# Gate's u in seven products, with the way back's weights resident and gate's v through the weight ring

**Profiler page.** One profiled execution on the slowest core, in us unless ns is written; L12 is line 12 of the kernel. 1 busy time (PEld: TensorE's weight loads), 2 busy tenths in 40 slices (PEclk: granted clock), 3 DMA queues, 4 the chain that ended last, 5 costly groups with the idle time before them and its releaser, 6 DMA issues.

```text
span 714.0 us, 15843 instructions
## 1 busy us (share of the span) xinstructions
PE 689.5 (97%) x6600; PEld 646.3 (91%) x6600; DVE 467.6 (65%) x675; ACT 315.7 (44%) x462; POOL 217.5 (30%) x254
## 2 busy tenths in 40 slices
PE   3898999999999999999999999999999999999998
PEld 3677888898989899999998999989999899998998
DVE  3569546676454655465587868777697767977475
ACT  3558437886655467553442513134141341313400
POOL 1899101125354235527650211110211202022010
PEclk9789999999999999999999999999999999999999
DMA  8976145555763775369968677742768328591082
GB/s 335 327 252 230 46 151 192 196 170 177 238 221 105 252 260 165 115 210 323 400 243 322 264 288 248 258 171 76 274 215 274 126 88 318 182 319 57 18 298 88
DMA packets 57325, 151.56 MB, mean 212 GB/s; under 512 B 5424, under 2 KB 36912, under 8 KB 52784
## 3 DMA queue, kind: packets, MB, share of 16 engines
q1 hardware_dynamic: 43296, 79.90, 32.4%
q0 software_dynamic: 13968, 70.79, 27.9%
HBM read 113.58 MB, written 37.09 MB: 211 GB/s over the span
## 4 chain that ended last, share of the span: by engine, by line
PE 89%; ACT 4%; DVE 3%; issue 3%; DMA 1%; DVEq 0%; ACTq 0%
PE ps L947 16%; PE ps L948 16%; PE ps L949 16%; PE ps L835 8%; PE ps L837 8%; PE ps L836 8%; PE ps L823 4%; PE ps L825 3%; PE ps L824 3%; PE ps L797 2%; PE ps L773 2%; PE ps L783 1%; PE ps L808 1%; DVE zf L1165 1%; DVE z_l L1174 1%
## 5 line engine op out<-in xcount | busy, mean ns | idle before, releaser
L835 PE MATMUL ps<-tok_h,z_h 128*128 128x384 f32 x384 | 133.3, 347 | 3.3 <-DVE z_l L1174 3.0
L837 PE MATMUL ps<-tok_h,z_l 128*128 128x384 f32 x384 | 129.7, 338 | 0.0
L836 PE MATMUL ps<-tok_l,z_h 128*128 128x384 f32 x384 | 129.3, 337 | 0.0
L835 PEld LDWEIGHTS ps<-tok_h,z_h 128*128 128x128 f32 x384 | 72.6, 189 | 6.5 <-issue 3.3
L836 PEld LDWEIGHTS ps<-tok_l,z_h 128*128 128x128 f32 x384 | 72.6, 189 | 0.5
L837 PEld LDWEIGHTS ps<-tok_h,z_l 128*128 128x128 f32 x384 | 72.6, 189 | 0.0
L734 POOL DMA_DIRECT2D ring_w<-sg_dram x28 | 15.0, 537 | 145.5 <-PE ps L949 121.4
L949 PE MATMUL ps<-ring_w,v_op_l 128*128 128x384 f32 x168 | 56.1, 334 | 0.0
L947 PE MATMUL ps<-ring_w,v_op_h 128*128 128x384 f32 x168 | 56.1, 334 | 0.0
L948 PE MATMUL ps<-ring_w,v_op_h 128*128 128x384 f32 x168 | 56.1, 334 | 0.0
L656 POOL TENSOR_TENSOR xT_l<-xT_f,xT_h 128x512 fp32r<-128x512 f32 x17 | 21.9, 1290 | 95.5 <-ACT xT_f L1597 77.9
(11 more groups left out here) (167 smaller groups left out, 1762.5 us busy)
## 6 DMA issues: line engine op xcount, KB each, us to landing
ring_w<-sg_dram POOLq DMA_DIRECT2D x28, 1152.0 KB, 5.4
a_qk<-in_qk SPq DMA_DIRECT2D x24, 768.0 KB, 5.4
a_v<-in_v SPq DMA_DIRECT2D x24, 520.0 KB, 6.1
ring_w<-ch_dram POOLq DMA_DIRECT2D x21, 512.0 KB, 4.3
ring_w<-wo_dram POOLq DMA_DIRECT2D x16, 512.0 KB, 4.6
sg_dram<-ring_w SPq DMA_DIRECT2D x21, 384.0 KB, 7.8
u_o<-xT_dram SPq DMA_DIRECT2D x32, 192.0 KB, 3.7
uT_dram<-u_o SPq DMA_DIRECT2D x32, 192.0 KB, 4.0
```

The source lines that it names most:

```text
L835: nc.tensor.matmul(o, z_h[:, s, d], tk_h[:, w], start=(s == 0), stop=False)
L836: nc.tensor.matmul(o, z_h[:, s, d], tk_l[:, w], start=False, stop=False)
L837: last = nc.tensor.matmul(o, z_l[:, s, d], tk_h[:, w], start=False, stop=(s == 2 * TILES - 1))
```

**Starting point.**

| what | before |
| --- | --- |
| median of three runs | 716.82 us |
| profiled execution: its own time, its span | 715.82 us, 714.0 us |
| TensorE (PE) busy | 689.5 us, 97% |
| VectorE (DVE) busy | 467.6 us, 65% |
| ScalarE (ACT) busy | 315.7 us, 44% |
| GpSimd (POOL) busy | 217.5 us, 30% |
| mean granted TensorE clock | 0.986 |
| chain that ended last: PE, ACT, DVE, issue | 89%, 4%, 3%, 3% |
| the chain's lines L947, L948, L949 (`multiply`) | 16% each |
| DMA | 151.56 MB, mean 212 GB/s |

**Computes.**

```python
u = x + y                                   # x: attention's output, y: the token mix
x2 = u + np.maximum(u @ w_ch, 0.0)          # channel product
h = x2 @ w_in                               # 512 -> 1024
h = 0.5 * h * (1.0 + np.tanh(c * (h + 0.044715 * h ** 3)))
u, v = (h[..., :d_ff // 2], h[..., d_ff // 2:])
v_n = (v - mu) / np.sqrt(var + 1e-06) * g_ln          # mu, var over v's row
v_s = np.einsum('ts,bsd->btd', w_sg, v_n) + b_sg[None, :, None]
gated = u * v_s
return x2 + gated @ w_out                   # the way back
```

**Modification.** Gate's u (WU) is computed as seven products like CH and SG. Its weights are combined by GpSimd while the rows are prepared (`WU_ROWS`, `add_term`), and the activations are combined per batch on VectorE (`add_x`, `low_xs`) and ScalarE (`high_xs`). WV's and WU's weights now come through the ring in each batch; WV's first two rows are set aside in `wv_aside` for the first batch. The weights of the way back stay on chip in `wo_w`. Four of the seven products of each such stage (6, 7, 4 and 3) accumulate onto the PSUM bank of an earlier one, with a copy by ScalarE taken between (`copy_sum`), so that VectorE adds three times (`add_up`) where it added seven times. The normalisation of v moves from VectorE to ScalarE (`normalise_v`), with a small VectorE operation (`mean_v`) in front. The order of the seven products has 5 ahead of 4.

```diff
-    ROWS = DC + DC + FC
+    WU_ROWS = ((6, ((1, 1), (-1, 2), (-1, 3), (1, 0))), (2, ((1, 2), (1, 3), (-1, 0))), (4, ((1, 2), (1, 3))),
+               (3, ((1, 0), (-1, 2))), (0, ((1, 0),)), (1, ((1, 1),)), (5, ((1, 3),)))
+    ROWS = 7 + DC + FC
-    ORDER = (1, 2, 6, 7, 4, 5, 3)
+    ORDER = (1, 2, 6, 7, 5, 4, 3)
+    ADDED = (6, 7, 4, 3)
-    CH, WV, WU, SG, WO, BATCH = 0, 7, 13, 21, 28, 36
+    CH, WV, WU, SG, WO, BATCH = 0, 14, 20, 34, 48, 56
+    CH_PAIRS = (0, 4, 2)
+    WU_PAIRS = (2, 6, 4)
+    SG_PAIRS = (0, 4, 6)
+    PAIR_OF = {1: 0, 6: 0, 7: 0, 4: 0, 2: 1, 5: 2, 3: 2}
-    FIRST_ROW_AT = NT - ROWS
+    ROW_TILES = (3, 2, 1, 1, 1, 1, 1, 1, 0, 1, 1, 1, 1, 1, 1)
...
+            def add_term(c, k):
+                pool.wait_ge(row_loaded, 16 * row_pieces(c, k))
...
+                nc.gpsimd.tensor_tensor(row_f, row_f, row_term, ALU.add if sign > 0 else ALU.subtract)\
+                    .then_inc(row_sum, 1)
...
-            for n in range(LAST_X + 1, FIRST_ROW_AT):
-                split_xT(n)
+            pool.wait_ge(tok_split, GATE - THETAS)
             load_row(0)
+            n = LAST_X + 1
             for c in range(ROWS):
-                split_xT(FIRST_ROW_AT + c)
+                tiles = ROW_TILES[c]
+                for k in range(1, max(terms_of(c), tiles + 1)):
+                    if k <= tiles:
+                        split_xT(n)
+                        n += 1
+                    if k < terms_of(c):
+                        add_term(c, k)
                 split_row(c)
                 if c + 1 < ROWS:
                     load_row(c + 1)
...
+            def load_wu(b, i, first=False):
+                pool.wait_ge(mm_done, b * BATCH + (CH + 2 * (i + 4) if i < 4 else WU))
...
+                nc.gpsimd.dma_start((ring_w[:, WU_PLACE[i], 0:2 * WCH]), wu_dram[i]).then_inc(wu_loaded[i], 16)
...
                 for i in range(TILES):
                     power(b, i)
-                load_sg(b, 4)
-                load_sg(b, 5)
-                load_sg(b, 6)
-                for k in range(FC):
-                    load_wo(b, k)
+                for i in range(4, 7):
+                    load_wu(b, i)
+                for i in range(7):
+                    load_sg(b, i)
...
-            def seven(ready, terms, n, free):
+            def seven(pairs, ready, terms, n, free):
                 for i, p in enumerate(ORDER):
                     ready(i)
-                    free(i)
                     for m in range(2):
-                        last = multiply(ps[:, SEVEN_BANKS[i] + m, 0:TH], terms(i, m), n)
-                    last.then_inc(mm_done, 1)
+                        free(p, m)
+                        multiply(ps[:, pairs[PAIR_OF[p]] + m, 0:TH], terms(i, m), n, onto=p in ADDED)\
+                            .then_inc(mm_done, 1)
...
-                    multiply(ps[:, U_BANKS[r], 0:TH], u_terms(), DC).then_inc(mm_done, 1)
+                seven(WU_PAIRS, wu_ready, lambda i, m: small_terms(WU_PLACE[i], X_OF[ORDER[i]], m), 2, wu_free)
...
+                low_xs(4)
                 add_v(0)
+                add_v(1)
+                add_up(WU, WU_PAIRS, hu_at, wu_copied, wu_added, 2, 2, C11)
+                add_v(2)
+                low_v(0)
+                add_up(WU, WU_PAIRS, hu_at, wu_copied, wu_added, 5, 6, C22)
+                add_v(3)
                 low_v(1)
-                add_v(1)
-                add_v(2)
                 low_v(2)
-                add_v(3)
-                for i in range(3, 7):
-                    low_v(i)
+                low_v(3)
+                low_v(4)
+                add_up(WU, WU_PAIRS, hu_at, wu_copied, wu_added, 3, 4, C12)
+                low_v(5)
+                low_v(6)
...
+                def normalise_v(i):
+                    act.wait_ge(shiftv_ready, b * TILES + i + 1)
+                    nc.scalar.activation(v_f[:, i, :], v_g[:, i % 3, :], ACT.Identity, bias=shift_v[:, i % 2, 0:1],
+                                         scale=rstd[:, i % 2, 0:1]).then_inc(vf_ready, 1)
```

More of the change, by code:

```diff
@@ L149, in build @@
     x_op = [pair(f"x_op{i}", 2, X_AT + 8 * QUARTER * i) for i in range(4)]
-    WU_AT = X_AT + 8 * QUARTER * 4
-    wu_w = at("wu_w", [P, 2, DC, HALF], F32R, WU_AT)
-    assert WU_AT + 16384 <= Z_AT
+    XS_AT = X_AT + 8 * QUARTER * 4
+    xs_op = [pair(f"xs_op{i}", 2, XS_AT + 8 * QUARTER * i) for i in range(4)]
+    assert XS_AT + 8 * QUARTER * 4 <= Z_AT
     sums = at("sums", [P, 4, QUARTER], F32, Z_AT)
@@ new lines, in row_to, with row_pieces, row_sums @@
+    def row_to(c, part):
+        cols = slice(part * WCH, (part + 1) * WCH)
+        if c < 7:
+            return wu_dram[WU_ROWS[c][0], :, cols]
+        return wv_dram[c - 7, :, cols] if c < 7 + DC else wo_dram[:, part, c - 7 - DC, :]
+    def row_pieces(c, k):
+        return sum(terms_of(i) for i in range(c)) + k + 1
+    def row_sums(c, k):
+        return sum(terms_of(i) - 1 for i in range(c)) + k
+    ORDER = (1, 2, 6, 7, 5, 4, 3)
+    ADDED = (6, 7, 4, 3)
+    AT = {p: i for i, p in enumerate(ORDER)}
@@ L693, in _ @@
                     load_row(c + 1)
+            assert n == NT
             def make_low(j):
@@ L740, in batch @@
             def batch(b, first=False, last=False):
+                for k in range(2 if first else 0, DC):
+                    load_wv(b, k, first)
+                for i in range(4):
+                    load_wu(b, i, first)
                 if first:
[L743 to L746, removed]
+                    nc.gpsimd.dma_start(wo_w[:, 0, :, :], wo_dram[:, 0]).then_inc(wo_loaded, 16)
@@ L943, in _, with multiply @@
                         transpose_x(n)
-            def multiply(o, terms, n):
+            def multiply(o, terms, n, onto=False):
                 for k, (sh, sl, mh, ml) in enumerate(terms):
-                    nc.tensor.matmul(o, sh, mh, start=(k == 0), stop=False)
-                    nc.tensor.matmul(o, sh, ml, start=False, stop=False)
-                    last = nc.tensor.matmul(o, sl, mh, start=False, stop=(k == n - 1))
+                    nc.tensor.matmul(o, sh, mh, start=(k == 0 and not onto), stop=False, skip_group_check=onto)
+                    nc.tensor.matmul(o, sh, ml, start=False, stop=False, skip_group_check=onto)
+                    last = nc.tensor.matmul(o, sl, mh, start=False, stop=(k == n - 1), skip_group_check=onto)
                 return last
@@ L982, in ch_ready, with ch_free @@
                     pe.wait_ge(u_low, b * 7 + i + 1)
[L984 to L993, removed]
+                def ch_free(p, m):
+                    if p in (6, 7, 4):
+                        pe.wait_ge(ch_copied, b * 6 + 2 * (6, 7, 4).index(p) + m + 1)
+                    elif p == 3:
+                        pe.wait_ge(ch_added, b * 3 + 2)
+                    elif m == 0 and not first:
+                        pe.wait_ge(o_ready, b * REGIONS - {1: 2, 2: 4, 5: 6}[p])
+                    elif m == 0:
+                        pe.wait_ge(*{1: (shift_ready, NT), 2: (rest_b, NT), 5: (x_ready, NT)}[p])
+                        if p == 2:
                             pe.wait_ge(xT_split, NT)
-                seven(ch_ready, lambda i, m: small_terms(CH_PLACE[i], u_op[i], m), 2, ch_free)
+                seven(CH_PAIRS, ch_ready, lambda i, m: small_terms(CH_PLACE[i], u_op[i], m), 2, ch_free)
                 if first:
-                    pe.wait_ge(wv_loaded, 16)
+                    pe.wait_ge(u_ready, NR)
+                else:
+                    pe.wait_ge(o_ready, b * REGIONS)
                 for i in range(TILES):
@@ new lines, in v_terms @@
+                            if first and k < 2:
+                                h, l = wv_aside[:, k, 0:HALF], wv_aside[:, k, HALF:]
+                            else:
+                                place = (WV_PLACE_FIRST if first else WV_PLACE)[k]
+                                h, l = place_h(place, HALF), place_l(place, HALF)
+                            yield x_op[d][0][:, j % 2, q], x_op[d][1][:, j % 2, q], h, l
+                    if i == 2:
+                        pe.wait_ge(ch_added, b * 3 + 1)
+                    elif i == 4:
+                        pe.wait_ge(x2_ready, b * 4 + 3)
@@ new lines, in batch, with wu_ready, wu_free @@
+                    multiply(ps[:, V_BANKS[i], :], v_terms(), DC).then_inc(mm_done, 1)
+                X_OF = {1: x_op[0], 2: x_op[2], 3: x_op[1], 6: xs_op[1], 7: xs_op[2], 5: xs_op[0], 4: xs_op[3]}
+                def wu_ready(i):
+                    pe.wait_ge(wu_loaded[i], b * 16 + 16)
+                    if ORDER[i] in XS_ORDER:
+                        pe.wait_ge(xs_low, b * 4 + XS_ORDER.index(ORDER[i]) + 1)
+                def wu_free(p, m):
+                    if p in (6, 7, 4):
+                        pe.wait_ge(wu_copied, b * 6 + 2 * (6, 7, 4).index(p) + m + 1)
+                    elif p == 3:
+                        pe.wait_ge(wu_added, b * 3 + 2)
+                    elif p == 1 and m == 0:
```

(166 more changed lines are left out.)

250 lines of the change are left out of this document (137 added, 113 removed).

**After the run.** The kernel now needs 1.0% more time.

The changed kernel takes 722.93 us (median of four runs, 720.94 to 724.88); the kernel before, beside it, 716.08 us (715.24 to 717.04). The ratio is 1.0101, with a 95% interval of 1.0082 to 1.012: slower by 6.9 us. The profiled execution took 721.45 us, its span is 719.6 us, against 714.0 us before.

What follows compares the result with a forecast made beforehand. The prediction took TensorE to bound the kernel where the change acts. From 716.8 us it took 8.3 us for fewer matmuls and added 1.2 us for hand-overs: 709.7 us, range 706.5 to 716.5.

Steps and rivals of the forecast that it cites:

- The saving, 12 matmuls in four batches at 0.173 us, 8.3 us: Gate's u: seven products of twelve matmuls (84) replace eight regions of twelve (96) per batch, saving 8.3 us on TensorE.
- Most loads have a stage's lead: DMA queue: some 3.5 MB more a batch at 0.49 to 0.77 share, most loads a stage ahead; no time counted.
- The hand-overs, about 0.3 us a batch: Tight waits around gate's v, gate's u and the sequence product: about 0.3 us a batch, 1.2 us in all.
- the later quarter for gate's v: Gate's v needs the quarter that product 4, second last, completes; part of the 0.3 us a batch.
- the u loads behind the sixth power: The last three loads of gate's u wait behind the sixth power; part of the 0.3 us a batch.
- the second bank pair: The sequence product's second bank pair waits for gate's u's last addition, behind five low parts; part of 0.3 us a batch.
- VectorE is about level: VectorE, per batch: loses eight additions and six normalisations, gains three additions, four sums and four low parts; about no net change.
- It fits barely; I count nothing for it: GpSimd's early rows: one holds the queue some 8 us, against a tile each 10 us or so; no time counted.
- The strongest way to slower: Early rows idle TensorE some 2 us for each of five tiles, gate's hand-overs cost 1 us a batch: near 722 us.

**Why the prediction was wrong.**

The forecast was 709.7 us, faster with a chance of 0.77; the change measured 722.93 us, 1% slower than before. The main cause is that the sequence product's loads came too close together for the DMA: with half their bytes (but for the first four loads), and nothing else changed, the kernel took 714.98 us, 7.9 us less.

**The saving, 12 matmuls in four batches at 0.173 us, 8.3 us: right.** Gate's u went from 16.67 to 14.59 us in each batch. With eleven of these matmuls left out of the kernel before, it took 708.96 us, 7.3 us less.

**"Most loads have a stage's lead": this is the step that failed.** The prediction compared an average DMA share, 0.49 to 0.77, with 3.5 MB more a batch, and did not ask when the loads could be issued. Keeping the ring busy with gate's v and gate's u takes away the places into which four of the seven sequence loads used to be issued 32.6 us or more ahead. All seven, 8.3 MB, were now issued within 20 us, which would be about 410 GB/s even without the other loads; the DMA ran at 370 to 380 GB/s at a share of 0.97 to 1.02, a load took 9.1 us instead of 5.4, and the fifth product stood in three of four batches. The stages lasted 26.2, 23.0, 24.0 and 21.84 us instead of 21.84 to 21.96: 7.6 us. Cutting the traffic of gate's v and u to an eighth in the later batches brought the second and third to 22.6 and 22.1 us. The late place alone does not stop TensorE: the fourth batch issues its loads as late, with less traffic beside them, and did not stop. No run gave the sequence loads their early places back.

**The hand-overs, about 0.3 us a batch: mis-sized by not looking at the first batch.** In the later batches none of the hand-overs that it named (the later quarter for gate's v, the u loads behind the sixth power, the second bank pair) cost anything: channel product and gate's v kept their 14.56 and 16.36 us. In the first batch the channel product lost 4.56 us: 2.9 us of a stop and 1.7 us at half clock. Subtractions in an unbroken row on GpSimd stretched one VectorE sum from 0.95 to 6.47 us; ScalarE's copy, which the third product now needs, came behind it. With GpSimd held back until the sums were done, the sum took 1.94 us and the stage 15.6 us. The kernel took 721.09 us, 1.8 us less, a difference within the noise. In its profiled execution, the longest of ten, a load of gate's v that GpSimd issues behind its subtractions came late, and that stage lasted 20.1 us instead of 16.4; with two more cuts beside the same wait the two stages lasted 15.7 and 16.6 us. "VectorE is about level" counted its work, and not the port it shares.

**"It fits barely; I count nothing for it", on GpSimd's rows: wrong by 2 to 3 us.** From its first to its eleventh region the token mix took 97.1 us instead of 94.5, and 97.1 to 97.4 us in three further executions with the same rows. A row's wait for its stores took 5.7 us in one place against the 3.7 us counted, and the tile stood behind it. With the rows' additions left out and the first row after six tiles it was 94.5 us again; with the additions left out and the rows early, 97.5 us. So early rows cost this much without their additions; what the additions cost at the changed kernel's places was not separated. Which waits tie the changed kernel's delay to the tiles stays open.

**The strongest way to slower ended near 722 us, which is where the time fell, but mostly by another road:** it took 10 us from the rows and 4 from the gate's hand-overs; the traces show 2 to 3 us from the rows, 7.6 us from loads and 4.6 us in the first channel product. That the sum comes out near is luck.

Two clock drops belong to the losses as well. Right after the stops of 2.9 and 2.7 us TensorE was granted half clock for 3.4 us each; the stops of 1.0 and 2.1 us in the later batches had none. They are contained in the 4.56 and 7.6 us above.

**What to carry to other kernels.**

When resident weights are moved into a ring, the question is which loads the ring will no longer hold ahead: add up the bytes that have to be issued between the freeing of the places and their use, and divide by that time, stage by stage, not by the mean over the span. Work taken from a busy TensorE comes out at its pitch, but the kernel gains it only if no other buffer's lead is shortened with it. Look at the first pass through a loop by itself: there the preparation of one engine still runs beside the work of the others.

**What the runs showed of the hardware.**

- A VectorE sum of two SBUF tiles of 128x768 took 6.47 us beside back-to-back GpSimd subtractions of 1.3 us, and 0.95 us alone. In the kernel before, the two went in turns instead: such sums took 1.46 to 2.05 us, and GpSimd's subtractions up to 2.0 us. Why the sum was held through the whole row in one and not in the other is open.
- The DMA delivered 370 to 380 GB/s over stretches of 40 us, at a share of 0.97 to 1.02; the median landing of a load of 1152 KB rose from 5.4 to 9.1 us.
- In the changed kernel the stops of TensorE of 2.9 and 2.7 us were each followed by 3.4 us of granted clock at half level, which began within 0.7 us of its going on; the stops of 2.1 and 1.0 us were not. The length of the stop does not decide it alone: with the rows moved, a stop of 2.2 us was followed by half clock too.
